# Second layer of a routed expert block as three fp32r products, with the high and low parts split in every visit

## What was changed

The second layer of the experts is computed as three fp32r products in place of one fp32 product.

- `hid` becomes `hid_h` and `hid_l`. ScalarE writes both rectified halves of each visit, rounded to fp32r (`hidden_high`). VectorE writes both low halves from the same PSUM banks (`hidden_low`): max(x, 0) minus the high part.
- In every visit ScalarE rounds the 8 x 384 columns of this expert's W2 into `W2h` in GW2 = 4 groups of 768 columns (`weights_high`), and VectorE subtracts (`weights_low`) into `W2l`, two groups ahead of the add of the visit before and two behind it. Both have one buffer; a group of `W2h` is written again when down(v-1) has read it (`w2_read`, for the last group `down_ok`).
- `down` takes 8 x 3 = 24 fp32r matmuls, waits for each group of `w2_low_ok`, and alternates between banks 4 and 5, so that it waits for the add of two visits before.
- `xT` becomes a ring of XR = 12 tiles, `W2h` lies on `at_row`, which the sorting has done with.
- The visit loops of ScalarE and VectorE, rolled before, are written out, and ScalarE waits for the plan before its first visit. On ScalarE a visit is: token tile, hidden halves, weight groups. TensorE's loops and `up` stay, but for the semaphore of the hidden halves.

```diff
+XR = 12
+GW2 = 4
...
+        W2h = nc.alloc_sbuf_tensor_at("W2h", [P, GW2, KF * DM // GW2], F32R, offset=shared)
...
-        xT = sb("xT2", [P, NT, DM])
+        xT = sb("xT2", [P, XR, DM])
...
-        hid = sb("hid", [P, 2, KF * P])
+        W2l = sb("W2l", [P, GW2, KF * DM // GW2], F32R)
+        hid_h, hid_l = (sb(n, [P, 2, KF * P], F32R) for n in ("hid_h", "hid_l"))
...
+            def hidden_high(v):
+                p = v % 2
+                if v >= 2:
+                    act.wait_ge(s["down_ok"], v - 1)
+                for half in range(2):
+                    act.wait_ge(s["up_ok"], v * 2 + half + 1)
+                    nc.scalar.activation(hid_h[:, p, half * 512:(half + 1) * 512], banks[2 * p + half][:], ACT.Relu).then_inc(s["hid_high_ok"], 1)
+
+            def weights_high(v):
+                ex_ = act.value_load(plan[0:1, 1, v:v + 1], min_val=0, max_val=E - 1)
+                base = act.snap(ex_ % 2 * (KF * DM))
+                act.wait_ge(s["expert_in"], ex_ + 1)
+                for g in range(GW2):
+                    if v:
+                        if g < GW2 - 1:
+                            act.wait_ge(s["w2_read"], (v - 1) * (GW2 - 1) + g + 1)
+                        else:
+                            act.wait_ge(s["down_ok"], v)
+                    nc.scalar.activation(W2h[:, g], w2raw[:, bass.ds(base + g * GC, GC)], ACT.Copy).then_inc(s["w2_high_ok"], 1)
...
+            act.wait_ge(s["planned"], 1)
+            act.wait_ge(s["sorted_ok"], 1)
+            for v in range(VISITS):
+                if 1 <= v and v + 1 < NT:
+                    tile_out(v + 1)
+                hidden_high(v)
+                weights_high(v)
...
+            def hidden_low(v):
+                p = v % 2
+                for half in range(2):
+                    at = slice(half * 512, (half + 1) * 512)
+                    dve.wait_ge(s["hid_high_ok"], v * 2 + half + 1)
+                    nc.vector.scalar_tensor_tensor(out=hid_l[:, p, at], in0=banks[2 * p + half][:], scalar=0.0, in1=hid_h[:, p, at],
+                                                   op0=ALU.max, op1=ALU.subtract).then_inc(s["hid_low_ok"], 1)
+
+            def weights_low(v, groups):
+                ex_ = dve.value_load(plan[0:1, 1, v:v + 1], min_val=0, max_val=E - 1)
+                base = dve.snap(ex_ % 2 * (KF * DM))
+                for g in groups:
+                    dve.wait_ge(s["w2_high_ok"], v * GW2 + g + 1)
+                    nc.vector.tensor_tensor(W2l[:, g], w2raw[:, bass.ds(base + g * GC, GC)], W2h[:, g], ALU.subtract).then_inc(s["w2_low_ok"], 1)
...
+            for v in range(VISITS):
+                hidden_low(v)
+                weights_low(v, range(GW2 // 2))
+                if v:
+                    add(v - 1)
+                weights_low(v, range(GW2 // 2, GW2))
             add(VISITS - 1)
...
             def down(v, p):
-                pe.wait_ge(s["hid_lo_ok"], v + 1)
-                pe.wait_ge(s["hid_hi_ok"], v + 1)
-                if not isinstance(v, int) or v >= 1:
-                    pe.wait_ge(s["added"], v)
...
+                if not isinstance(v, int) or v >= 2:
+                    pe.wait_ge(s["added"], v - 1)
+                pe.wait_ge(s["hid_low_ok"], v * 2 + 2)
                 for j in range(KF):
-                    ins = nc.tensor.matmul(banks[4][:, 0:DM], hid[:, p, j * P:(j + 1) * P], w2f[:, bass.ds(w2b + j * DM, DM)], start=(j == 0), stop=(j == KF - 1))
+                    g, at = j // (KF // GW2), j % (KF // GW2) * DM
+                    if at == 0:
+                        pe.wait_ge(s["w2_low_ok"], v * GW2 + (g + 1))
+                    for k, (h_, w_) in enumerate(((hid_h, W2h), (hid_h, W2l), (hid_l, W2h))):
+                        ins = nc.tensor.matmul(banks[4 + p][:, 0:DM], h_[:, p, j * P:(j + 1) * P], w_[:, g, at:at + DM],
+                                               start=(j == 0 and k == 0), stop=(j == KF - 1 and k == 2))
+                    if at + DM == GC and g < GW2 - 1:
+                        ins.then_inc(s["w2_read"], 1)
                 ins.then_inc(s["down_ok"], 1)
```

More of the change, by code:

```diff
@@ L884, in experts @@
         slot_a, slot_b = sb("slot_a", [P, NT]), sb("slot_b", [P, NT])
+        shared = nc.sbuf_base
         at_row = sb("at_row", [P, NT, P])
+        W2h = nc.alloc_sbuf_tensor_at("W2h", [P, GW2, KF * DM // GW2], F32R, offset=shared)
         in_col = sb("in_col", [P, NT, NT])
@@ L907, in experts @@
         names = ("cst_in decided ranked rows_ok sent_ok sorted_ok saux_ok exp_ok planned "
-                 "tokens_ok w_in0 w_in1 expert_in gathered0 gathered1 gathered2 gathered3 xT_ok xT_out up_ok hid_lo_ok hid_hi_ok "
+                 "tokens_ok w_in0 w_in1 expert_in gathered0 gathered1 gathered2 gathered3 xT_ok xT_out up_ok hid_high_ok hid_low_ok w2_high_ok w2_low_ok w2_read "
                  "down_ok added acc_zero weigh_ok wl_in").split()
@@ L913, in experts @@
         ident = cmat[:, 0, :]
+        w2raw = W2[:].rearrange("p s f -> p (s f)")
+        GC = KF * DM // GW2
         block = ctx.enter_context(nc.Block())
@@ L959, in _, with tile_out @@
             nc.scalar.activation(chosen[:], chosen[:], ACT.Exp, scale=-1.0).then_inc(s["exp_ok"], 1)
-            def tile_out(n, dyn=None):
+            def tile_out(n):
                 act.wait_ge(s["xT_ok"], n + 1)
-                nc.scalar.activation(xT[:, bass.ds(n, 1), :].rearrange("p o d -> p (o d)"), banks[6 + n % 2 if isinstance(n, int) else 6][:, 0:DM], ACT.Copy).then_inc(s["xT_out"], 1)
+                nc.scalar.activation(xT[:, n % XR, :], banks[6 + n % 2 if n < 2 else 6][:, 0:DM], ACT.Copy).then_inc(s["xT_out"], 1)
@@ L1080, in add @@
                 a = acc[:, bass.ds(tile * DM, DM)]
[L1081 to L1091, removed]
+                nc.vector.scalar_tensor_tensor(out=a, in0=banks[4 + v % 2][:, 0:DM], scalar=wm[:, 0:1], in1=a, op0=ALU.mult, op1=ALU.add).then_inc(s["added"], 1)
+            for v in range(VISITS):
[4 more added lines that the diff above has]
+                weights_low(v, range(GW2 // 2, GW2))
             add(VISITS - 1)
@@ L1133, in up @@
                 slot = pe.snap(ex_ % 2)
-                xb = pe.snap(tile * DM)
+                xb = pe.snap(tile % XR * DM)
                 xf = xT[:].rearrange("p n d -> p (n d)")
@@ L1139, in rows @@
                         if not isinstance(v, int) or v >= 2:
-                            pe.wait_ge(s[("hid_lo_ok", "hid_hi_ok")[half]], v - 1)
+                            pe.wait_ge(s["hid_low_ok"], v * 2 + (half - 3))
                         for j in range(4 * half, 4 * half + 4):
```

3 lines of the change are left out of this document (removed).

## The computation

```python
# 1: a linear attention with a complex, data-dependent decay: (4, 8, 768, 48) -> x, 3072 tokens x 384
# 2: routed experts, N, D, E, F = 3072, 384, 8, 1024
logits = x @ w_gate
e_idx = np.argmax(logits, axis=1)
...
for e in range(E):
    mask = e_idx == e
    ...
    h = np.maximum(x[mask] @ w1[e], 0.0)
    ye = h @ w2[e]
    out[mask] = gate_w[mask, None] * eom[mask, e, None] * ye
# 3: a last layer, 384 -> 768 -> 384
h = np.maximum(np.maximum(x @ w1, x @ w2), x @ w3)
return h @ w_out
```

## Baseline

| | us |
|---|---|
| median of 3 runs | 1230.67 |
| lowest, highest | 1224.7, 1235.65 |
| profiled execution, its own time | 1231.18 |
| its span, first to last instruction | 1229.1 |
| TensorE busy | 1059.7 (86%) |
| VectorE busy | 521.0 (42%) |
| ScalarE busy | 447.2 (36%) |
| mean granted TensorE clock | 0.885 |

### Its profile

The page is one execution under the profiler, slowest core; times in us unless marked ns, Lnnn a source line. Parts: engine busy times, 40 slices in busy tenths (PEclk is TensorE's granted clock), DMA queues, the critical chain, the costliest instruction groups (busy, mean ns, idle before and its releaser), DMA issues. The chain is left out here.

```text
span 1229.1 us, 26908 instructions
## 1 busy us (share of the span) xinstructions
PE 1059.7 (86%) x10184; PEld 837.7 (68%) x10185; DVE 521.0 (42%) x1215; ACT 447.2 (36%) x756; POOL 214.3 (17%) x193
## 2 busy tenths in 40 slices
PE   0786877797797779837999999999979999999997
PEld 0364655565475556637778887777858888888886
DVE  3577876785885887862111111111142221122210
ACT  7667665865675685410101101100032222222211
POOL 1213221211222121222000000000002222222222
PEclk9868876875876877866999999999989999999999
DMA  9213331432342231065033213202000000000000
GB/s 188 50 30 76 75 77 35 92 79 43 64 92 48 47 66 40 16 219 211 21 117 122 89 52 122 102 1 103 0 0 1 27 7 20 26 1 27 7 20 26
DMA packets 172051, 74.92 MB, mean 61 GB/s; under 512 B 152864, under 2 KB 165280, under 8 KB 171936
## 3 DMA queue, kind: packets, MB, share of 16 engines
q1 hardware_dynamic: 165408, 59.15, 19.1%
q0 software_dynamic: 3072, 9.44, 2.3%
q10 hardware_dynamic: 3456, 4.72, 1.1%
HBM read 63.86 MB, written 9.44 MB: 60 GB/s over the span
## 5 line engine op out<-in xcount | busy, mean ns | idle before, releaser
L1143 PE MATMUL B<-xT,W 128*128 x1488 | 174.0, 278 | 1.3 <-ACT xT L963 1.3
L1143 PEld LDWEIGHTS B<-xT,W 128*128 128x128 f32 x1488 | 171.8, 194 | 3.9 <-issue 1.8
L1161 PE MATMUL B<-W,hid 128*128 x496 | 165.2, 486 | 1.1 <-DVE acc L1081 1.1
L1161 PEld LDWEIGHTS B<-W,hid 128*128 128x128 f32 x496 | 91.9, 190 | 59.2 <-issue 1.7
L1325 PE MATMUL L<-zT,high 128*128 128x512 f32 x324 | 127.2, 393 | 2.2 <-DVE zT_low L1284 2.2
L1325 PE MATMUL L<-zT,low 128*128 128x512 f32 x324 | 127.1, 392 | 0.0
L1325 PE MATMUL L<-zT_low,high 128*128 128x512 f32 x324 | 127.1, 392 | 0.0
L296 POOL TENSOR_TENSOR qn<-qe,trig 128x384 f32<-128x384 f32 x48 | 57.8, 1205 | 322.9 <-ACT trig L368 251.0
L1081 DVE SCALAR_TENSOR_TENSOR acc<-B,wm,acc 128x384 f32 x31 | 19.2, 618 | 206.9 <-PE B L1161 206.9
L1227 POOL TENSOR_TENSOR h_low<-h_full,hz 128x512 fp32r<-128x512 f32 x36 | 46.4, 1289 | 331.5 <-ACT hz L1262 331.5
L620 DVE TENSOR_TENSOR T<-M,fac 96x192 f32<-96x192 f32 x192 | 91.0, 474 | 2.4
(11 more groups left out here) (167 smaller groups left out, 1806.5 us busy)
## 6 DMA issues: line engine op xcount, KB each, us to landing
W<-in_moe_w SPq DMA_DIRECT2D x16, 1536.0 KB, 10.1
are<-in_a_re SPq DMA_DIRECT2D x12, 384.0 KB, 3.9
aim<-in_a_im SPq DMA_DIRECT2D x12, 384.0 KB, 5.2
qin<-in_q SPq DMA_DIRECT2D x24, 192.0 KB, 3.3
kin<-in_k SPq DMA_DIRECT2D x24, 192.0 KB, 3.6
vin<-in_v SPq DMA_DIRECT2D x24, 192.0 KB, 2.8
vblk<-in_v SPq DMA_DIRECT2D x96, 48.0 KB, 2.4
attention_rows<-ysb ACTq DMA_DIRECT2D x24, 192.0 KB, 2.8
```

The lines of the kernel that those rows point to most:

```text
L1143: ins = nc.tensor.matmul(banks[2 * p + half][:, j % 4 * P:(j % 4 + 1) * P], W1[:, w, c * FF + j * P:c * FF + (j + 1) * P], xf[:, bass.ds(x ...
L1161: ins = nc.tensor.matmul(banks[4][:, 0:DM], hid[:, p, j * P:(j + 1) * P], w2f[:, bass.ds(w2b + j * DM, DM)], start=(j == 0), stop=(j == KF ...
```

## Forecast, written ahead of the run

TensorE's own stream was taken to bound the expert stage; 31 visits x 0.99 us plus 0.7 us at the end gave 31.4 us off 1231.18, 1199.8, forecast as 1199 us for the median, range 1190 to 1212.

## Measured

| | before | after |
|---|---|---|
| median of 4 runs | 1230.04 | 1202.84 |
| lowest, highest | 1224.7, 1235.65 | 1194.79, 1207.85 |
| profiled execution, its own time | 1231.18 | 1194.79 |
| its span | 1229.1 | 1193.0 |

What follows compares the result with a forecast made beforehand.

Steps and rivals of the forecast that it cites:

- The bound: Expert stage: TensorE's own stream sets the time, busy 10.85 of 10.85 us in a visit before the change.
- The pace of the product: Down: 24 fp32r matmuls at the last layer's 0.174 us take 4.17 us instead of 5.16, 0.99 us less a visit.
- The sum: Whole kernel: 31 x 0.99 + 0.7 = 31.4 us off the profiled execution's 1231.18 us, giving 1199.8.
- The rival of fp32r at the fp32 record's overhead: Down: a product takes 162.5 ns, 3.90 us a down, 39.8 us off in all, 1191 us; chance 3%.
- the one of loads that are not hidden: Down: a 188 ns load before each product, 8.4 us a down, 1330 us; no chance of its own.
- The cover: Expert visits: ScalarE's and VectorE's splitting fits under TensorE's 9.86 us, last low group done 7.7 us after the previous down starts.
- "2.6 us" of slack: Expert visits: slack of the splitting chain if TensorE's queue wants all groups before the first product; otherwise 5 us.
- VectorE's load: Expert visits: VectorE's work a visit, 6.02 us plus up to 0.9 us for three register loads, taken as 6.9 us.
- The rival's deciding point: Expert visits: VectorE becomes the bound, slower than before from a 1.94 us subtraction; at 2.2 us 1264 us; chance 3%.
- The end: Last down: the 1.07 us wait for the add goes, about 0.35 us come back for low group 2, net gain 0.7 us.
- The clock after the seam: Last layer's first twelve products run at the lower clock; their number may change, kept at zero, 2.5 us each side.

Runs made afterwards that it cites:

- The run with four more groups: Changed kernel with each of VectorE's four low weight groups computed twice, once into a spare tile: median 1204.88 us, ratio 0.9768 to the kernel before.
- low three times: Changed kernel with each of VectorE's four low weight groups computed three times, eight groups more a visit: median 1322.72 us, ratio 1.0735 to the kernel before.
- split once: Changed kernel with W2 split in visit 0 alone, later visits reusing those parts: median 1201.96 us, ratio 0.9745 to the kernel before.
- low twice, half: Changed kernel with only two of VectorE's four low weight groups computed twice: one run, visit 9.86 us, stage 314.6 us.

## Looking back

### Why the prediction was right

The mechanism, the place and the size of the stage held, step by step.

**The bound.** TensorE's stream sets the stage before and after: 10.85 of 10.85 us, 9.86 of 9.86.

**The pace of the product.** 0.174 us taken from the last layer is the pace here too, and a visit became 0.99 us shorter, 9.86 and 9.53 us; the products undone bring the time back. By starts a down itself takes 4.26 us, not 4.17, since its first product is followed only after 0.26 us; the up takes 5.28 instead of 5.36, since its last record is followed after 0.03 us instead of 0.11. The sum had neither term, and they cancel. The rival of fp32r at the fp32 record's overhead (0.1625 us) is excluded, as its visits would be 9.59 us; so is the one of loads that are not hidden: 188 ns of load for each 174 ns of product, with 24 loads a down, and no gap.

The formula for one matmul that the prediction cited from the Trainium skill ("TensorE: Matmul & The Clock Gate", "Back-to-back issue gap") gives that 0.1625 us, and this trace disagrees with it for fp32r. The Trainium skill's sentence on weight loads (same page, "The mechanism", under packing), that they overlap running matmuls only where the row group differs, doesn't hold for this stream either.

**The cover.** Splitting W2 once instead of 31 times changes the stage by 0.35 us; rounding twice or subtracting twice leaves the visit at 9.87. The chain's times held: last low group at T + 7.5 (7.7 predicted), the next down at T + 9.86. The prediction's "2.6 us" of slack, should all groups be wanted before the first product, doesn't come out of its own figures: 9.86 - 7.7 = 2.2. Measured it is 2.4.

**VectorE's load** was mis-sized: 6.9 us a visit with register loads. The run with four more groups puts it at 9.61 - 4 x 0.87 = 6.1 us, because subtractions in a row start every 0.87 us instead of 0.95, and because of the three register loads a visit only one shows on the full engine (the 0.30 us of "issue" behind the add, in the rows of "low three times"); the other two cost nothing. It did no harm, since it was an upper end, but the slack is 3.7 us a visit and not 3. The rival's deciding point was therefore too near: not 1.94 us for a subtraction but 0.87 + (10.85 - 6.1)/4 = 2.1, as the distance between two starts. The run with eight more groups bears this out: each group then takes 2.73 us, and 6.1 + 4 x (2.73 - 0.87) = 13.5 us is within 0.1 of the mean visit.

**The end.** 1.24 us gone and 0.29 to 0.35 back, for low group 2, as worked out; 0.9 us in all where 0.7 was forecast.

**The clock after the seam.** Kept at zero; 13 products were slow where 12 were before, and the last layer took 0.27 us more. The 2.5 us a side were not needed here, which was in part luck: over the 13 profiles 6 to 14 products are slow, and the last layer takes 311.8 to 313.5 us, the longer the more of them.

**The total.** The expert stage's 31.55 us is 0.15 from the sum. The median of 1202.84 is 4 us above the forecast of 1199. I put that down to the scatter of the attention stage, below, which is not shown for these runs, as only one of the four has a profile. The run with W2 split once has the same stage to 0.35 us; its attention ended 8.8 us later than after's, and its execution took 1201.99 us against 1194.79. So that the median came within 4 us of the forecast tests little, where single runs of after stand 13 us apart; the stage is the test.

### What to carry to other kernels

Three fp32r products for one fp32 product pay by their columns: with 384 of them 3 x 0.174 against 0.645 us, a fifth less; with 192 or 128 a matmul costs 0.11 us whatever its columns, as long as it loads 128. By that, three would be 0.33 us (an estimate) where up's fp32 product of 128 columns takes two records, 0.22: that half is no candidate as it stands. Splitting operands again in every visit was free but for 0.35 us at the last down, and stays so as long as the splitting engine's back-to-back pace, not its recorded durations, stays under the visit; the hinge is sharp, so measure it with a doubled load. And where totals scatter by more than the effect, cut the stage at two instructions that both kernels share.

### What I had not expected of the hardware

**Recorded durations overlap.** Two subtractions of 768 columns take 1.83 us together, 0.955 each in the record, 0.87 from start to start. On ScalarE the run with roundings twice shows 7.45 us busy where the durations add up to 8.4. A sum of durations overstates a full engine, by about a tenth for instructions of this size.

**The scatter sits in the first stage.** The clearing of `acc`, GpSimd's first work behind attention, starts at 534.51 before and 529.71 after; in the kernel before with the second bank alone, at 548.64:

```profile
548.64 7.78 POOL L945 MEMSET acc<- 128x9216 f32 x1 [23.97 <-POOLq L101]
```

Over the 13 profiles it lies between 529.5 and 548.6, though all of them run the same attention code. The visits repeat far better: from the first down to down(29) it is 312.01 us in all three profiles with fp32 products and 283.44 in after, split once and low twice, half. In the attention stage the granted clock moves between its two levels (means of 0.70 to 0.95 over pieces of 100 us), at other times in each execution. Which of the two brings the other about stays open.
